# One more slot of the first expert placed ahead of the last routing, and slots counted in registers

**Trace summary.** The page is one execution under the profiler, slowest core; times in us unless marked ns, Lnnn a source line. Parts: engine busy times, 40 slices in busy tenths (PEclk is TensorE's granted clock), DMA queues, the critical chain, the costliest instruction groups (busy, mean ns, idle before and its releaser), DMA issues.

```text
span 468.6 us, 9988 instructions
## 1 busy us (share of the span) xinstructions
PE 428.2 (91%) x3732; PEld 358.5 (76%) x3732; DVE 289.9 (62%) x681; ACT 219.6 (47%) x327; POOL 52.2 (11%) x70
## 2 busy tenths in 40 slices
PE   2676799999899999999999699999999999999991
PEld 2565688798798988989777478888888888888880
DVE  3567886685687767867695466224822384746951
ACT  2446477535346364462571164225522373837830
POOL 0000000000200101002002111111111210112010
PEclk9959899999999999999999989999999999999997
DMA  8889653699980722802621399112741175665710
GB/s 309 333 318 379 254 167 92 188 406 405 373 317 2 297 108 90 315 0 69 246 112 48 111 408 357 45 45 69 242 161 45 24 230 218 194 225 173 245 30 12
DMA packets 25027, 89.74 MB, mean 192 GB/s; under 512 B 3294, under 2 KB 3422, under 8 KB 24992
## 3 DMA queue, kind: packets, MB, share of 16 engines
q1 hardware_dynamic: 19344, 73.23, 42.9%
q0 software_dynamic: 5360, 16.04, 10.5%
q10 hardware_dynamic: 288, 0.02, 0.0%
HBM read 57.70 MB, written 32.62 MB: 193 GB/s over the span
## 4 chain that ended last, share of the span: by engine, by line
PE 68%; DMA 12%; DVE 11%; issue 4%; ACT 2%; SPq 1%; POOL 0%; POOLq 0%; DVEq 0%; ACTq 0%
PE PS L616 19%; PE PS L633 18%; PE PS L458 9%; PE PS L525 8%; PE PS L508 4%; PE PS L624 3%; DMA RAW<-wmix 2%; PE PS L601 2%; DVE EL L1153 2%; DMA WGB<-wrows 1%; DMA VV<-tiles 1%; DMA QK<-tiles 1%; DVE KK L1003 1%; DMA FL<-AB 1%; DMA STC<-ST 1%
## 5 line engine op out<-in xcount | busy, mean ns | idle before, releaser
L1153 DVE TENSOR_TENSOR EL<-ERAW,EH 128x1024 fp32r<-128x1024 f32 x56 | 66.4, 1218 | 2.8 <-ACT EH L827 2.8
L827 ACT ACTIVATE EH<-ERAW 128x1024 fp32r<-128x1024 f32 x56 | 57.5, 1055 | 15.5 <-PE PS L633 8.8
L1229 DVE TENSOR_TENSOR HL<-PS,HH 128x512 fp32r<-128x512 f32 x32 | 22.0, 690 | 59.9 <-ACT HH L841 59.9
L458 PE MATMUL PS<-XHI,WHI 128*128 128x256 f32 x192 | 55.4, 289 | 0.0
L458 PE MATMUL PS<-XHI,WLO 128*128 128x256 f32 x192 | 53.9, 281 | 0.0
L458 PE MATMUL PS<-XLO,WHI 128*128 128x256 f32 x192 | 53.9, 281 | 0.0
L616 PE MATMUL PS<-EH,XSH 128*128 128x512 f32 x128 | 51.4, 401 | 1.4 <-DVE XSL L1159 1.4
L616 PE MATMUL PS<-EH,XSL 128*128 128x512 f32 x128 | 52.5, 410 | 0.0
L616 PE MATMUL PS<-EL,XSH 128*128 128x512 f32 x128 | 51.4, 402 | 0.0
L633 PE MATMUL PS<-EH,HH 128*128 128x512 f32 x120 | 50.0, 416 | 0.0
L633 PE MATMUL PS<-EL,HH 128*128 128x512 f32 x120 | 47.3, 394 | 0.0
(11 more groups left out here) (161 smaller groups left out, 822.5 us busy)
## 6 DMA issues: line engine op xcount, KB each, us to landing
ERAW<-wexp SPq DMA_DIRECT2D x56, 512.0 KB, 5.7
expert_rows<-ZR SPq DMA_DIRECT2D x6, 4112.0 KB, 16.4
QK<-tiles SPq DMA_DIRECT2D x12, 768.0 KB, 6.6
VV<-tiles SPq DMA_DIRECT2D x12, 520.0 KB, 6.3
RAW<-wmix POOLq DMA_DIRECT2D x10, 512.0 KB, 5.6
XR<-expert_rows POOLq DMA_DIRECT2D x17, 257.0 KB, 2.9
WGB<-wrows SPq DMA_DIRECT2D x9, 256.0 KB, 5.6
CO<-consts SPq DMA_DIRECT2D x1, 340.0 KB, 4.5
```

What stands on the lines that cost most here:

```text
L458: last = nc.tensor.matmul(PS[q % 2][:, half * 256:half * 256 + 256], w[:, c:c + P], x[:, k, :], start=n == 0, stop=n == 11)
L827: nc.scalar.activation(expert_part(EH1, EH2, w, c), ERAW[c][:], ACT.Copy).then_inc(ehi_done, 1)
L1153: nc.vector.tensor_tensor(expert_part(EL1, EL2, w, c), ERAW[c][:], expert_part(EH1, EH2, w, c).bitcast(F32), ALU.subtract).then_inc(elo_do ...
L1229: nc.vector.tensor_tensor(HL[:, 4 * part:4 * part + 4, :].rearrange("p k n -> p (k n)"), PS[2 + part][:, :], HH[:, 4 * part:4 * part + 4, ...
```

**Timings so far.**

| what | value |
|---|---|
| median of 3 runs | 472.59 us (472.36 to 477.89) |
| profiled execution: time, span | 470.21 us, 468.6 us |
| PE busy | 428.2 us (91%) |
| PEld, DVE, ACT, POOL busy | 358.5, 289.9, 219.6, 52.2 us |
| PE busy, granted clock, 257.0 to 264.5 us | 6.78 us of 7.5, 1.00 |
| PE busy, granted clock, 264.5 to 269.0 us | 0.65 us of 4.5, 1.00 |
| PE busy, granted clock, 269.0 to 274.8 us | 5.76 us of 5.8, 0.71 |
| PE busy, granted clock, 274.8 to 283.5 us | 8.70 us of 8.7, 1.00 |
| PE busy, granted clock, 283.5 to 296.0 us | 12.50 us of 12.5, 1.00 |

**Reference program.**

```python
def _moe2_ref(x, w_gate, w_local, w1, w2):
    logits = np.einsum('bsd,de->bse', x, w_gate)
    local_gate = 1.0 / (1.0 + np.exp(-np.einsum('bsd,de->bse', x, w_local).squeeze(-1)))
    for b in range(B):
        prev_e = -1
        for s in range(S):
            fresh_e = int(np.argmax(logits[b, s]))
            if s == 0 or local_gate[b, s] < 0.5:
                e = fresh_e
            else:
                e = prev_e if prev_e >= 0 else fresh_e
            prev_e = e
            ls = logits[b, s] - logits[b, s].max()
            p = np.exp(ls)
            p /= p.sum() + 1e-09
            h = np.maximum(x[b, s] @ w1[e], 0.0)
            out[b, s] = p[e] * (h @ w2[e])
```

**Change tried.** Slot 1 of the first expert now stands in straight code behind slot 0 on every engine. GpSimd loads its rows once the fifth pair has been scattered, before the last pair's scatter, and TensorE transposes them between two parts of slot 0's second layer. If the first expert had fewer than 256 rows when it was chosen, a flag (`AGAIN`) adds one slot to its count and moves its row offset back by 128, so that its second slot is worked again. VectorE does `h_lo(0, 0)` ahead of the table. `slot_table` is gone: each engine counts slots in a register, and reads an expert's count just before that expert's loop (ScalarE and VectorE one expert ahead). SyncE waits for three row loads, not two, before expert 1's weights. Not shown: the renamed semaphore and constants for one more slot, and VectorE's loops, which are changed as ScalarE's are.

```diff
@@ -281,13 +282,15 @@
         def pair_col(g):
             return g * 256 + g // (NPAIR // B) + 1
 
-        def slot_table(eng):
-
-            n = [eng.value_load(RT[0:1, e:e + 1], min_val=0, max_val=NT) for e in range(NE)]
-            first = [0]
-            for e in range(NE - 1):
-                first.append(first[e] + n[e])
-            return n, first
+        def slot_counter(eng, name, first):
+
+            count = nc.alloc_register(eng.engine, name)
+            eng.reg_mov(count, first)
+            return count
+
+        def slots_of(eng, e):
+
+            return eng.value_load(RT[0:1, e:e + 1])
 
         def mix_col(n):
 
...
@@ -640,8 +643,8 @@
                     ww = (EH2[0], EL2[0])[n % 2]
                     nc.tensor.matmul(PS[4][:, :], HH[:, f, :], ww[:, f * D:f * D + D], start=n == 0, stop=False)
 
-            def y_lo():
-                for f in range(FT):
+            def y_lo(steps):
+                for f in steps:
                     last = nc.tensor.matmul(PS[4][:, :], HL[:, f, :], EH2[0][:, f * D:f * D + D],
                                             start=False, stop=f == FT - 1)
                 return last
@@ -678,13 +681,13 @@
             pe.wait_ge(out_ready, 1)
             y_hi(range(8))
             h_transposed(1, 0)
+            x_slot(1, PS[5])
             pe.wait_ge(hhi_done, 2)
             y_hi(range(8, 16))
+            pe.wait_ge(hlo_done, 1)
+            y_lo(range(FT // 2))
             pe.wait_ge(hlo_done, 2)
-            y_lo().then_inc(y_done, 1)
-            pe.wait_ge(table_ready, 1)
-            n, first = slot_table(pe)
-            x_slot(1, PS[5])
+            y_lo(range(FT // 2, FT)).then_inc(y_done, 1)
 
             def slot(e, s):
                 w = e % 2
@@ -709,13 +712,23 @@
                 pe.wait_ge(hlo_done, 2 * s + 2)
                 y_passes(w, range(12, 24)).then_inc(y_done, 1)
 
-            with pe.If(n[0] > 1):
-                with pe.Fori(1, n[0]) as k:
-                    slot(0, k)
+            slot(0, 1)
+            count = slot_counter(pe, "pe_slot", 2)
+
+            def counted(e):
+                slot(e, pe.snap(count, min_val=2, max_val=NSLOT))
+                pe.reg_add(count, count, 1)
+
+            pe.wait_ge(table_ready, 1)
+            n = slots_of(pe, 0)
+            with pe.If(n > 2):
+                with pe.Fori(2, n):
+                    counted(0)
             for e in range(1, NE):
-                with pe.If(n[e] > 0):
-                    with pe.Fori(0, n[e]) as k:
-                        slot(e, first[e] + k)
+                n = slots_of(pe, e)
+                with pe.If(n > 0):
+                    with pe.Fori(0, n):
+                        counted(e)
 
 
         @block.scalar
...
@@ -885,20 +898,25 @@
             x2_out(NPAIR - 1, 0)
             x2_out(NPAIR, 1)
             route_exps(NPAIR - 1)
-            for part in range(2):
-                relu_part(0, part)
-                h_hi(0, part)
-            act.wait_ge(table_ready, 1)
-            n, first = slot_table(act)
-            x_hi(1, PS[5])
-
-            def slot(e, s, more):
+            for s in range(2):
+                for part in range(2):
+                    relu_part(s, part)
+                    h_hi(s, part)
+                if s:
+                    act.wait_ge(table_ready, 1)
+                    n0, n1 = slots_of(act, 0), slots_of(act, 1)
+                x_hi(s + 1, PS[5])
+
+            count = slot_counter(act, "act_slot", 2)
+
+            def slot(e, after):
+                s = act.snap(count, min_val=2, max_val=NSLOT)
 
                 def next_hi(*chunks):
-                    if more:
-                        with act.If(n[e + 1] > 0):
+                    if after is not None:
+                        with act.If(after > 0):
                             if chunks[0] == 0 and e:
-                                act.wait_ge(y_done, first[e] + 1)
+                                act.wait_ge(y_done, s + 1)
                             for c in chunks:
                                 expert_hi(e + 1, c, 1 - e % 2)
 
...
             for e in range(1, NE):
-                with act.If(n[e] > 0):
-                    slot(e, first[e], e + 1 < NE)
-                    with act.If(n[e] > 1):
-                        with act.Fori(1, n[e]) as k:
-                            slot(e, first[e] + k, False)
+                after = slots_of(act, e + 1) if e + 1 < NE else None
+                with act.If(n > 0):
+                    slot(e, after)
+                    with act.If(n > 1):
+                        with act.Fori(1, n):
+                            slot(e, None)
+                n = after
 
 
         @block.vector
...
@@ -1145,6 +1167,7 @@
                 link(tt(TV[4][:, 0:NE], TV[3][:, 0:NE], eights, ALU.mult))
                 link(red(TV[5][:, 0:1], TV[4][:, 0:NE], AX.X, ALU.add))
                 nc.vector.tensor_copy(RT[0:1, 3 * NE + 1:3 * NE + 2], TV[5][0:1, 0:1]).then_inc(first_ready, 1)
+                ts(AGAIN[:], TV[2][:, 0:1], float(2 * P * NE + 1), None, ALU.is_lt)
                 link(stt(REVX[:], TV[3][:, 0:NE], 1024.0, rev, ALU.mult, ALU.add))
 
             def expert_lo(e, i, c, w):
@@ -1252,6 +1275,7 @@
             one_hot(tail, PS[7][:, 16:18])
             probs(tail)
             place_rows(tail)
+            h_lo(0, 0)
 
             def et(v):
                 return v.rearrange("p (e t) -> p e t", e=NE)
@@ -1281,21 +1305,23 @@
             red(x_at, sq(TB[2]), AX.X, ALU.add)
             nc.vector.memset(first_at[:, 0:1], 0.0)
             link(red(n_at, sq(TB[3]), AX.X, ALU.add))
+            link(tt(n_at[:, 0:1], n_at[:, 0:1], AGAIN[:], ALU.add))
             link(nc.vector.tensor_tensor_scan(first_at[:, 1:NE + 1], ones[:, 0:NE], n_at, 0.0,
                                               ALU.mult, ALU.add))
-            ts(TV[0][:, 0:NE], x_at, float(CAP), None, ALU.mult)
-            link(ts(TV[0][:, 8:9], n_at[:, 0:1], 1.0, None, ALU.is_gt))
-            link(stt(TV[0][:, 9:10], TV[0][:, 0:1], float(P), TV[0][:, 1:2], ALU.add, ALU.subtract))
+            link(ts(TV[0][:, 0:NE], x_at, float(CAP), None, ALU.mult))
+            link(stt(TV[0][:, 0:1], AGAIN[:], -float(P), TV[0][:, 0:1], ALU.mult, ALU.add))
+            link(ts(TV[0][:, 8:9], n_at[:, 0:1], 2.0, None, ALU.is_gt))
+            link(stt(TV[0][:, 9:10], TV[0][:, 0:1], 2.0 * P, TV[0][:, 1:2], ALU.add, ALU.subtract))
             link(stt(TV[0][:, 10:11], TV[0][:, 8:9], TV[0][:, 9:10], TV[0][:, 1:2], ALU.mult, ALU.add))
-            nc.vector.tensor_copy(RT[0:1, 3 * NE + 2:3 * NE + 3], TV[0][0:1, 10:11]).then_inc(row_one, 1)
+            nc.vector.tensor_copy(RT[0:1, 3 * NE + 2:3 * NE + 3], TV[0][0:1, 10:11]).then_inc(row_two, 1)
             nc.vector.tensor_copy(RT[0:1, 0:NE], n_at[0:1, :])
             nc.vector.tensor_copy(RT[0:1, NE:2 * NE + 1], first_at[0:1, :])
             nc.vector.tensor_copy(RT[0:1, 2 * NE + 1:3 * NE + 1], x_at[0:1, :]).then_inc(table_ready, 1)
 
-            h_lo(0, 0)
             h_lo(0, 1)
+            x_lo(1, PS[5])
             dve.wait_ge(table_ready, 1)
-            n, first = slot_table(dve)
+            n0, n1 = slots_of(dve, 0), slots_of(dve, 1)
 
             def out_rows(s):
                 dve.wait_ge(osb_free, s + 1)
...
@@ -1305,7 +1331,6 @@
                                         ALU.mult).then_inc(out_ready, 1)
 
             out_rows(0)
-            x_lo(1, PS[5])
             dve.wait_ge(out_ready, 2)
             meta_now(1)
 
@@ -1324,12 +1349,21 @@
             link(red(TB[0][:, 0:NS], under, AX.X, ALU.add))
             nc.vector.tensor_copy(ROWS[:], TB[0][0:1, 0:NS]).then_inc(rows_table, 1)
 
-
-            def slot(e, s, more):
+            h_lo(1, 0)
+            h_lo(1, 1)
+            x_lo(2, PS[5])
+            out_rows(1)
...
@@ -1407,6 +1445,10 @@
                 flags_row(p)
                 state_column(p)
                 scatter(p)
+            pool.wait_ge(meta_done, 1)
+            pool.wait_ge(rows_scattered, 32 * (NPAIR - 1))
+            x_load(x0 * CAP + P)
+            pool.wait_ge(xr_loaded, 32)
             scatter(NPAIR - 1)
             pool.sem_inc(osb_free, 1)
             last_row = pool.to_reg(B * S - 1)
@@ -1419,15 +1461,18 @@
                 pool.indirect_dma_start(out, bass.IndirectOffsetOnAxis(ap=OIDX[:, 0:1], axis=0), OSB[:], None,
                                         bounds_check=last_row, oob_is_err=False).then_inc(scattered, 16)
 
-            pool.wait_ge(row_one, 1)
+            pool.wait_ge(row_two, 1)
             row = pool.value_load(RT[0:1, 3 * NE + 2:3 * NE + 3], min_val=0, max_val=NE * CAP - P)
-            pool.wait_ge(meta_done, 1)
+            pool.wait_ge(meta_done, 2)
             pool.wait_ge(rows_scattered, 16 * NT)
             x_load(row)
+            rows_out(0)
+            pool.wait_ge(scattered, 16)
+            pool.sem_inc(osb_free, 1)
             pool.wait_ge(table_ready, 1)
```

(59 more changed lines are left out.)

**After the run.** Faster: a run takes 1.3% less time than it did.

The changed kernel took 466.93 us (median of 4 runs, 464.0 to 468.28), the kernel before 472.48 us beside it. The ratio of the two is 0.9865, with a 95% interval of 0.9824 to 0.9907: faster by 1.3%. The profiled execution has a span of 462.4 us, against 468.6 us before.

A forecast was written before the change was run, and what follows sets the result against it. TensorE waiting for slot 1's rows was taken to set the time: 4.3 us idle time plus 2.0 us clock, less 0.3 us count reads, gives 6.0 us gained and 466.5 us forecast, range 465.0 to 469.8 us.

The forecast's parts named there:

- the mechanism: Between slots 0 and 1 of the first expert: TensorE waits for slot 1's late rows; loading them earlier ends the kernel earlier.
- The idle time: TensorE between slot 0's end and slot 1's start: 4.3 us of the 4.58 us idle stretch counted as removed.
- The clock: Slot 1 after the idle stretch: granted clock 0.71 for 5.8 us, 14.49 us against 12.5 us; 2.0 us removed.
- my sum: Whole kernel: 4.3 us idle time plus 2.0 us clock, less 0.3 us for count reads, a 6.0 us gain.
- The count reads: TensorE between experts: loads of a count, 0.5 us each, mostly hidden by twelve queued matmuls (2.8 us); 0.3 us lost.
- The rival: First expert had under 256 rows when chosen, so slot 1 is reworked: 12.5 us more, about 479 us; no separate chance given.
- wait for the single reads: TensorE between experts: if it fully waited for the count loads, the kernel would take 470 us.

**Why the prediction was right.**

The forecast was 466.5 us, in a range of 465.0 to 469.8 us, and no change of more than 2%. The measured 466.93 us (ratio 0.9865, interval 0.9824 to 0.9907) is in that range, and the mechanism is the one that was named.

**The main cause.** TensorE had nothing to do between slot 0 and slot 1 of the first expert, because slot 1's rows were loaded only after the last pair's scatter had landed. The change asks for them at 252.33 us and not at 263.48 us, and the gap of 4.58 us is gone. The changed kernel with that load alone put back behind the last scatter took 470.78 us (ratio to the kernel before 0.995, 0.9902 to 0.9999). Its trace is 3.49 us longer between slot 0's end and the last write. The kernel before with only the slot counters in registers and the counts read singly, and the load where it was, took 471.26 us (0.9975, 0.9938 to 1.0013). So the early load carries the larger part of the gain, 3.5 us of the 6.0 us in the traces. In the medians it carries more. With expert 1's weights loaded sooner in both, the changed kernel took 464.60 us with the early load and 470.61 us without it: 6.0 us, where those two traces differ by 3.67 us. No run shows why.

**The idle time, forecast 4.3 us.** It was 4.58 us. I took a little off for the transposes, but they fit into a wait of 0.7 us that TensorE had anyway while ScalarE wrote `HH`. The rows came sooner than I expected: their load, forecast to end near 256 us, took 2.9 us from 252.33 us. The table, which starts 0.4 us later, delayed nothing: XSL was there 1.9 us before it was needed.

**The clock, forecast 2.0 us.** Slot 1 went from 14.49 to 12.49 us, and its first 5.8 us from a granted clock of 0.71 (a mean of the 1.2 and 2.4 GHz levels) to 1.00. That idle time caused it, and not the burst of weight loads, which fell into the same stretch, is shown by two runs. The first is the kernel with only the counters changed: its gap was 3.7 us, and its clock 0.71. With 15 matmuls without use in its gap, the clock was 1.00 at the same DMA share of 1.02. The Trainium skill, in "TensorE: Matmul & The Clock Gate", Part 1, says that the clock has two levels and is set by how busy the array has been; that run agrees.

But my sum booked these 2.0 us on the early load, and the traces do not bear that out. With the load put back and the rest of the change kept, TensorE idled 3.25 us, and the clock stayed at 1.00; with the weight burst moved to slot 1 as well, it idled 3.4 us, still at 1.00. In the kernels in which it fell, the gap was 3.7 and 4.58 us. With the load put back, the gap was already 1.3 us shorter than in the kernel before. Three things make it so. TensorE starts the transposes 0.05 us after the rows land and not 0.57 us, as it no longer reads eight counts there, each with its range check. GpSimd starts the row load 0.75 us after the last scatter lands and not 1.16 us. It no longer takes the row number from the table, though that read itself had ended before the scatter landed, so the reason for these 0.4 us stays open. The last scatter took 3.24 us to land and not 3.81 us, which I do not put down to the change. One profile each is little to go by: if the clock always stayed up with the load put back, that kernel should be 1.9 us faster than with the counters alone, as in the traces, and its median is only 0.5 us lower. In how many executions the clock falls is not known.

The clock alone would not have given the 2.0 us either. With the useless matmuls the kernel took 471.62 us, no faster than without them (471.26 us): slot 2's rows, asked for inside the weight burst, took 6.28 us, and TensorE waited for them. In the changed kernel GpSimd asks for them at 262.99 us, ahead of the burst at 266.10 us, and they take 2.9 us. My sum left out that a faster slot 1 wants slot 2's rows sooner; the straight code met it.

**The count reads, forecast 0.3 us lost on TensorE.** The loss is 0.62 us, twice the forecast, and its place was wrong. TensorE idles at no border between experts; one read hides behind the twelve matmuls ahead of it. Eight together do not: read in one go, they stop TensorE for 0.72 us ahead of slot 2. The loss that is there comes from ScalarE and VectorE, which read the next expert's count and count the slots in their own chains. It shows late, where experts have one slot each and VectorE is busy for 11.93 us of 13.1 us. The chain that ended last, profile after:

```profile
424.44 0.28 ACTq L293
...
431.00 0.09 DVE META L1259
...
431.46 0.30 DVEq L293
...
432.04 0.07 DVE EL L1176
...
433.19 0.69 DVE HL L1252
433.88 0.04 issue
433.93 0.73 PE PS L636 x2
```

L293 is the read. VectorE has 0.96 us between its `META` copy and the next `EL`, against 0.47 us in the kernel before, and TensorE waits for HL. This slot takes 13.12 us (426.80 to 439.92), and holds 0.5 of the 0.62 us. Before, it took 12.62 us (433.47 to 446.09); with all eight counts read at once, but kept in registers from then on, 12.78 us (428.15 to 440.93). So in this slot the single reads make 0.34 of the 0.50 us, and counting in a register the rest. Over the whole stretch from slot 2 on they share it about evenly: with all counts at once it took 175.65 us, and 175.40 us without the 0.25 us behind the stop, between 175.09 us before and 175.71 us. The kernel with only the counters changed has the loss too (175.59 us), so it does not come from the early load. Against all counts at once, reading them singly wins 0.65 us in the traces; the medians do not show it, as all at once has the lower one (465.65 and 466.93 us).

**The sum, forecast 6.0 us.** The traces give 5.96 us. That it fits so closely is luck: the idle time was 0.28 us more than forecast, and the loss 0.32 us more.

**The rival.** If the first expert had had fewer than 256 rows when it was chosen, slot 1 would have been worked again, for 12.5 us. It did not happen: the next expert's weight split starts at 314.2 us, after five slots. Nor did TensorE wait for the single reads, which by my forecast would have given 470 us.

**Trace and median.** The traces differ by 6.2 us, the medians by 5.55 us. Slot 0 ended between 263.77 and 267.52 us in eight profiles, always 16.8 to 16.9 us after the fifth pair's last scatter was issued. The spread comes from ahead of the edits, and single executions differ by about as much as the early load is worth.

**What to carry to other kernels.**

Where a loop's first pass waits for data that is written last, ask whether that pass needs it at all: an early prediction (here, the expert with the most rows so far) lets its load start behind an earlier write, and a flag repairs the rare miss. Count an idle gap of the critical engine twice, once for its length and once for the clock after it, but do not book the clock on the one edit that closes the gap: in two traces here, edits that only shortened it went with the full clock. Ask too what the engine will want next once it is faster. A single scalar read into a register cost nothing here on an engine with 2.8 us of matmuls queued ahead of it, and delayed the slot on the engine that was the tightest of its stage.

**What the runs showed of the hardware.**

- One count read into a register takes 0.28 to 0.30 us of ScalarE's or VectorE's sequencer (L293 above). A read with a range adds `FUSED_REGOPS` and `SEQ_ASSERT`, 0.17 us on TensorE and ScalarE and 0.21 us on VectorE. Between the starts of the first and the eighth read lie 4.6 us on VectorE in the kernel before (260.5 to 265.1 us), with a range, and 2.7 us (261.4 to 264.1 us) in the changed kernel with all counts read at once, without one.
- The granted clock was 0.71 in the 5.8 us after 4.58 us and after 3.7 us from slot 0's end to slot 1's start, and 1.00 after 3.25 and 3.4 us, in one profile each. Four matmuls (the transposes) ran within each of these stretches. Where between them the clock turns, and whether it always does, is left open.
- A TensorE at the full clock gained nothing where a DMA came next: with the useless matmuls, slot 2's row load took 6.28 us inside a weight burst at a DMA share of 1.02. In the kernel before, the low clock had hidden that load: it took 7.0 us from 273.02 us, and TensorE wanted its rows at 280.13 us.
